# The last pass of a fused attention and expert network: the turn of h, the ranks, and expert 0's and 1's weights moved

### Which function is being tuned?

```python
# attention with keys and values pooled by 8, then a dense SiLU network; 4608 tokens of 512 numbers
x = _moe_ref(x=attention(q, k, v), w_in=w_in, w_out=w_out)        # 512 -> 2048 -> 512
# then each token with a positive skip score goes to the one expert with its largest logit
do_compute = x @ w_skip > 0                                        # 8 experts, 512 -> 1024 -> 512
out = x.copy()
xc = x[do_compute]
logits = xc @ w_gate
e_idx = np.argmax(logits, axis=1)
gate_w = softmax(logits)[np.arange(len(xc)), e_idx]
for e in range(8):
    mask = e_idx == e
    h = np.maximum(xc[mask] @ w1[e], 0.0)
    y[mask] = gate_w[mask, None] * (h @ w2[e])
out[do_compute] = xc + y
```

### What was edited?

Six things change. The turn of h's first half is issued after five products of the second half instead of eight. The ranks of a block are summed over its three tiles by TensorE in one group of PSUM, by seven products instead of two; VectorE's choose and find_place have fewer steps in a row, and the expert lists' ends are written after the places. VectorE makes the low parts of expert 0 between other work in the last block and its passage. Expert 1's loads are issued before the passage, and its first four high parts and first two low parts are made there. VectorE's copy of the token numbers, with its wait for GpSimd's last store, moves from the end of a tile to take_result of that tile. GpSimd clears e_kept.

```diff
                 store_y(NB - 2)
-                for i in range(2):
+                for i in range(4):
                     sp.wait_ge(lo_done, i + 1)
-                    load_piece(sp, 1, i)
+                    load_piece(sp, 1, FIRST_ORDER[i])
                 store_y(NB - 1)
+                for i in range(4, 7):
+                    sp.wait_ge(lo_done, i + 1)
+                    load_piece(sp, 1, FIRST_ORDER[i])
                 sp.wait_ge(ends_ready, 1)
...
                 def rank(b):
                     pe.wait_ge(mask_ready, b + 1)
                     after(pe, place_ready, b)
-                    for i, lhsT in enumerate((before, ones)):
-                        last = nc.tensor.matmul(p_t[:, i * BJ * NE:(i + 1) * BJ * NE], lhsT[:],
-                                                mask[:].rearrange("p j e -> p (j e)"), start=True, stop=True)
+                    nc.tensor.matmul(p_t[:, 0:(BJ + 1) * NE], before[:], mask[:].rearrange("p j e -> p (j e)"), start=True, stop=False)
+                    for j in range(BJ):
+                        for i in range(j + 1, BJ + 1):
+                            last = nc.tensor.matmul(p_t[:, i * NE:(i + 1) * NE], ones[:], mask[:, j, :], start=False,
+                                                    stop=j == BJ - 1)
                     last.then_inc(rank_ready, 1)
...
+                act.wait_ge(h_ready, LAST + 1)
+                for i in W1_PIECES:
+                    take_high(act, 1, i)
...
                         dve.wait_ge(s_last, BJ)
                         step(nc.vector.tensor_copy(score[:], p_last))
-                    step(nc.vector.tensor_scalar(active[:], score[:, :, 0], 0.0, None, ALU.is_gt))
                     step(nc.vector.tensor_reduce(best[:], logits, AX.X, ALU.max))
+                    nc.vector.tensor_scalar(active[:], score[:, :, 0], 0.0, None, ALU.is_gt)
+                    step(nc.vector.tensor_tensor(route[:], logits, top_logit, ALU.is_equal))
                     step(nc.vector.tensor_tensor(rows[b % 2][:, :, C_LOGIT:C_LOGIT + NE], logits, top_logit, ALU.subtract))
-                    step(nc.vector.tensor_tensor(route[:], logits, top_logit, ALU.is_equal))
                     step(nc.vector.tensor_tensor(route[:], route[:], descending[:].unsqueeze(1).to_broadcast([P, BJ, NE]), ALU.mult))
                     step(nc.vector.tensor_reduce(best[:], route[:], AX.X, ALU.max))
                     step(nc.vector.tensor_tensor(route[:], route[:], top_logit, ALU.is_equal))
+                    nc.vector.tensor_tensor(mask[:, 0:BJ, :], route[:], active[:].unsqueeze(2).to_broadcast([P, BJ, NE]), ALU.mult
+                                            ).then_inc(mask_ready, 1)
                     step(nc.vector.tensor_copy(rows[b % 2][:, :, C_TOKEN:C_TOKEN + 1], token[:].unsqueeze(2)))
                     step(nc.vector.tensor_scalar(token[:], token[:], float(BT), None, ALU.add))
-                    nc.vector.tensor_tensor(mask[:], route[:], active[:].unsqueeze(2).to_broadcast([P, BJ, NE]), ALU.mult
-                                            ).then_inc(mask_ready, 1)
+                    dve.wait_ge(mask_ready, b + 1)
+                    step(nc.vector.tensor_scalar(active[:], active[:], -NOWHERE, NOWHERE, ALU.mult, ALU.add))
 
                 def find_place(b):
                     dve.wait_ge(rank_ready, b + 1)
                     after(dve, scattered, 16 * BJ * b)
                     rank = p_t[:, 0:BJ * NE].rearrange("p (j e) -> p j e", e=NE)
-                    tile_sum = p_t[:, BJ * NE:2 * BJ * NE].rearrange("p (j e) -> p j e", e=NE)
-                    step(nc.vector.tensor_copy(base[:, 0, :], base[:, BJ, :]))
-                    for j in range(BJ):
-                        step(nc.vector.tensor_tensor(base[:, j + 1, :], tile_sum[:, j, :], base[:, j, :], ALU.add))
+                    step(nc.vector.tensor_tensor(route[:], rank, base[:].unsqueeze(1).to_broadcast([P, BJ, NE]), ALU.add))
+                    step(nc.vector.tensor_tensor(route[:], route[:], mask[:, 0:BJ, :], ALU.mult))
+                    step(nc.vector.tensor_reduce(place[:], route[:], AX.X, ALU.add))
+                    nc.vector.tensor_tensor(place_i[:], place[:], active[:], ALU.add).then_inc(place_ready, 1)
+                    step(nc.vector.tensor_tensor(base[:], p_t[:, BJ * NE:(BJ + 1) * NE], base[:], ALU.add))
                     if b == NB - 1:
-                        nc.vector.tensor_copy(ends[:], base[0:1, BJ, :]).then_inc(ends_ready, 1)
-                    step(nc.vector.tensor_tensor(route[:], rank, base[:, 0:BJ, :], ALU.add))
-                    step(nc.vector.tensor_tensor(route[:], route[:], mask[:], ALU.mult))
-                    step(nc.vector.tensor_reduce(place[:], route[:], AX.X, ALU.add))
-                    step(nc.vector.tensor_scalar(active[:], active[:], -NOWHERE, NOWHERE, ALU.mult, ALU.add))
-                    step(nc.vector.tensor_tensor(place[:], place[:], active[:], ALU.add))
-                    nc.vector.tensor_copy(place_i[:], place[:]).then_inc(place_ready, 1)
+                        nc.vector.tensor_copy(ends[:], base[0:1, :]).then_inc(ends_ready, 1)
...
+                        if b == NB - 1 and f >= 7:
+                            first_low(FIRST_ORDER[f - 7])
+                for i in FIRST_ORDER[3:5]:
                     first_low(i)
                 add_y(NB - 1)
+                for i in FIRST_ORDER[5:7]:
+                    first_low(i)
                 choose(NB - 1)
                 find_place(NB - 1)
                 count_tiles()
-                for i in range(2, NR):
-                    first_low(i)
+                first_low(FIRST_ORDER[7])
+                for i in range(2):
+                    dve.wait_ge(hi_done, i + 1)
+                    take_low(1, i).then_inc(lo_done, 1)
...
-            stored, sent = sem("e_stored"), Count(sem("e_sent"), 1)
+            stored, sent = sem("e_stored"), Count(sem("e_sent"), 2)
...
-                load_weights(1, range(2, NR))
+                sp.wait_ge(lo_done, NR)
+                load_piece(sp, 1, FIRST_ORDER[NR - 1])
...
-                            if half == 1 and n == 2 * DC:
+                            if half == 1 and n == DC + 1:
                                 transpose_h(0)
...
-                act.wait_ge(half_out, 16 * NB)
-                take_high(1, range(2))
                 high_xT(0)
                 act.wait_ge(e_rows_in, 16)
                 act.wait_ge(cleared, 3)
                 nc.scalar.activation(e_kept[:, 0, :], e_rows[:], ACT.Copy).then_inc(kept.sem, 1)
-                take_high(1, range(2, 4))
...
                 def take_result(i):
 
+                    sent.wait(dve, i)
+                    nc.vector.tensor_copy(token_i[:], e_kept[:, bass.ds((i + 2) % 2, 1), C_TOKEN:C_TOKEN + 1].rearrange("p a n -> p (a n)"))
                     y_ready.wait(dve, i + 1)
...
 
                     e_done.wait(dve, i + 1)
                     nc.vector.reduce_sum(gate[:], e8[:], AX.X).then_inc(g_chain, 1)
-                    dve.wait_ge(g_chain, 4 * i + 1)
+                    dve.wait_ge(g_chain, 3 * i + 1)
                     nc.vector.tensor_scalar(gate[:], gate[:], 1e-9, None, ALU.add).then_inc(g_chain, 1)
-                    dve.wait_ge(g_chain, 4 * i + 2)
+                    dve.wait_ge(g_chain, 3 * i + 2)
                     nc.vector.reciprocal(gate[:], gate[:]).then_inc(g_chain, 1)
-                    sent.wait(dve, i)
-                    nc.vector.tensor_copy(token_i[:], e_kept[:, bass.ds(i % 2, 1), C_TOKEN:C_TOKEN + 1].rearrange("p a n -> p (a n)")
-                                          ).then_inc(g_chain, 1)
-                    dve.wait_ge(g_chain, 4 * i + 4)
+                    dve.wait_ge(g_chain, 3 * i + 3)
 
                 nc.vector.memset(p_y[:], 0.0).then_inc(cleared, 1)
                 nc.vector.memset(gate[:], 0.0).then_inc(cleared, 1)
-                nc.vector.memset(e_kept[:], 0.0).then_inc(cleared, 1)
+                low_xT(0)
                 dve.wait_ge(cleared, 3)
-                low_xT(0)
-                take_lows(1, W1_PIECES)
+                take_lows(1, W1_PIECES[2:])
...
+                nc.gpsimd.memset(e_kept[:], 0.0).then_inc(cleared, 1)
```

More of the change, by code:

```diff
@@ L145, in network @@
     list_rows = mem.put("list_rows", [1, LIST], I32)
-    base = mem.put("base", [P, BJ + 1, NE])
+    base = mem.put("base", [P, NE])
     ends = mem.put("ends", [1, NE], I32)
@@ L203, in network @@
     route = route_mem.put("route", [P, BJ, NE])
-    mask = route_mem.put("mask", [P, BJ, NE])
+    mask = route_mem.put("mask", [P, BJ + 1, NE])
     best = route_mem.put("best", [P, BJ])
@@ L256, in load_piece, with take_high @@
                 sp.dma_start(e_raw[i][:].rearrange("p (t n) -> p t n", t=2), w2_v[e * DC + i - DC]).then_inc(e_in[i], 16)
+        def take_high(act, e, i):
+            act.wait_ge(e_in[i], 16 * e + 16)
+            nc.scalar.activation(ew[e % 2][0][i][:], e_raw[i][:], ACT.Copy).then_inc(hi_done, 1)
```

(11 more changed lines are left out.)

### What does the profiler show before the change?

One profiled execution on the slowest core, in us unless ns is written; L12 is line 12 of the kernel. 1 busy time (PEld: TensorE's weight loads), 2 busy tenths in 40 slices (PEclk: granted clock), 3 DMA queues, 4 the chain that ended last, 5 costly groups with the idle time before them and its releaser, 6 DMA issues. The chain is left out here.

```text
span 1423.2 us, 20252 instructions
## 1 busy us (share of the span) xinstructions
PE 1337.0 (94%) x7016; PEld 1149.5 (81%) x7016; DVE 741.9 (52%) x1767; ACT 503.6 (35%) x960; POOL 232.1 (16%) x210
## 2 busy tenths in 40 slices
PE   5689999999999999999999999999588999999897
PEld 4567888888888899999999999999476777777676
DVE  6565565554541135656676565676676222223743
ACT  3445454553553232121222212123274222223733
POOL 3543543412320110000000000000100000000000
PEclk9789999999999999999999999999789999999999
DMA  9626656445412382321022332121487111111721
GB/s 206 158 70 172 160 143 156 130 136 134 121 66 75 118 291 87 113 100 59 31 89 101 111 112 74 41 81 68 166 290 263 38 45 37 45 38 45 273 76 39
DMA packets 136032, 162.22 MB, mean 114 GB/s; under 512 B 45042, under 2 KB 90098, under 8 KB 135952
## 3 DMA queue, kind: packets, MB, share of 16 engines
q1 hardware_dynamic: 130832, 148.99, 34.2%
q0 software_dynamic: 5120, 12.19, 2.3%
HBM read 109.05 MB, written 56.98 MB: 117 GB/s over the span
## 5 line engine op out<-in xcount | busy, mean ns | idle before, releaser
L729 PE MATMUL p_h<-x_hi,win_hi 128*128 128x384 f32 x768 | 266.1, 347 | 0.0
L1175 DVE TENSOR_TENSOR g_lo<-g_full,g_hi 128x384 fp32r<-128x384 f32 x192 | 119.5, 623 | 276.9 <-ACT g_hi L1022 276.9
L729 PE MATMUL p_h<-x_hi,win_lo 128*128 128x384 f32 x768 | 260.3, 339 | 0.0
L729 PE MATMUL p_h<-x_lo,win_hi 128*128 128x384 f32 x768 | 259.4, 338 | 0.0
L1020 ACT ACTIVATE g_full<-p_h 128x384 f32<-128x384 f32 x192 | 94.0, 490 | 406.7 <-PE p_h L729 406.5
L759 PE MATMUL p_y<-wout_hi,g_hi 128*128 128x512 f32 x576 | 232.2, 403 | 0.0
L759 PE MATMUL p_y<-wout_hi,g_lo 128*128 128x512 f32 x576 | 227.5, 395 | 0.0
L759 PE MATMUL p_y<-wout_lo,g_hi 128*128 128x512 f32 x576 | 227.2, 394 | 0.0
L1654 PE MATMUL pe_y<-e,hT 128*128 128x512 f32 x672 | 173.6, 408 | 16.4 <-DVE hT L1739 16.4
L1269 DVE CUSTOM_DVE_ANT_0 product<-rows,w_score 128x512 f32<-128x512 f32 x297 | 186.8, 688 | 0.0
L1643 PE MATMUL pe_h<-e,exT 128*128 128x512 f32 x672 | 170.8, 403 | 2.0 <-DVE exT L1726 2.0
(11 more groups left out here) (163 smaller groups left out, 1430.9 us busy)
## 6 DMA issues: line engine op xcount, KB each, us to landing
e_raw<-in_moe_w SPq DMA_DIRECT2D x64, 512.0 KB, 5.1
xT_hi<-x_hi SPq DMA_DIRECT2D x24, 384.0 KB, 4.0
xT_lo<-x_lo SPq DMA_DIRECT2D x24, 384.0 KB, 4.7
y_half<-y_sb SPq DMA_DIRECT2D x12, 768.0 KB, 5.1
x_hi<-xT_hi SPq DMA_DIRECT2D x12, 768.0 KB, 6.2
x_lo<-xT_lo SPq DMA_DIRECT2D x12, 768.0 KB, 7.9
rows<-y_half SPq DMA_DIRECT2D x12, 768.0 KB, 4.6
out<-rows SPq DMA_DIRECT2D x12, 768.0 KB, 4.4
```

What stands on the lines that cost most here:

```text
L729: last = nc.tensor.matmul(p_h[s % 2][:, 0:BT], win[pw][:, slot, ch * P:(ch + 1) * P], x[px][:, ch, cols], start=ch == 0 and i == 0, stop=c ...
L1175: nc.vector.tensor_tensor(g[s % G_RING][1][:], g_full[s % 2][:], g[s % G_RING][0][:].bitcast(F32), ALU.subtract).then_inc(g_lo_done, 1)
```

### How fast was the old version?

| | |
|---|---|
| median of 3 runs | 1427.43 us |
| profiled execution | 1425.02 us |
| its span in the profile | 1423.2 us |
| mean granted TensorE clock | 0.975 |
| TensorE busy | 1337.0 us (94%) |
| VectorE busy | 741.9 us (52%) |
| ScalarE busy | 503.6 us (35%) |
| upper part's ranks in TensorE's stream | 574.9 to 1015.3 us |
| TensorE idle in the passage | 15.10 us ahead of 1031.32 us |
| products of the experts | from 1034.4 us on |

### Faster or slower?

Change in run time: -0.3%.

The changed kernel takes 1420.36 us (median of 8 runs, 1419.62 to 1421.04) against 1424.84 us for the kernel before in the same comparison; the ratio is 0.997, interval 0.9959 to 0.998. That is 4.5 us less. One of the eight runs of the kernel before took 3377.54 us; without it the median would be 1424.51. The profiled span falls by 4.6 us, from 1423.2 to 1418.6 us.

What follows compares the result with a forecast made beforehand. TensorE was taken to bound the kernel nearly everywhere the change acts, VectorE at short experts; -10 - 7 + 12 - 0.5 gave about -6 us, so 1421.5 us, range 1412 to 1430.

Steps and rivals of the forecast that it cites:

- The early turn of h: Long expert, ahead of the first product with w2: 0.47 us saved per tile over 22 or so tiles, 10 us less.
- The token copy's wait: Short experts, where VectorE sets the pace: removing the token copy's wait for GpSimd gives 7 us less.
- 4 us of wait: Short experts: two waits of the token copy, 4.1 us, lie ahead of VectorE's eight pieces; removing them gives 4 us.
- 3 us of clock: Short experts: products behind TensorE's gaps run at the lower clock; avoiding that gives about 3 us more.
- The rank products: Upper dense network, TensorE's stream without slack: five more products per block at 0.23 us, 11 blocks, 12 us more.
- narrower products might be cheaper: Rank products in the upper dense network: narrower ones may cost a little less than the 0.23 us each.
- a slower kernel: Rank products with hardly hidden weight loads, 0.38 us each, cost 21 us instead of 12; time 1431; slower by over 2%: 0.01.
- The passage: Between dense network and experts: shorter VectorE chain, slower rank products and emptier expert start sum to near nothing, 0.5 us less.
- VectorE's chain of small steps: In the passage: some nine small steps fewer, about 1.8 us shorter.
- the seven rank products, at the lower clock: In the passage: five more rank products than before, at the lower clock, give about 2 us back.
- the emptier start of the expert block: End of the passage: the expert block's emptier start saves some 0.5 us.

### Why was the prediction right?

**The outcome.** The change moved the time by only -4.5 us (1424.84 to 1420.36 us) because two edits that save about 17 us in the expert block stand against one that costs about 12 us in the stage before it. The cost is TensorE's: the ranks of a block of 384 tokens became seven small products instead of two, in a stream that has no idle time there. With the former two products and VectorE's former steps around them, and everything else changed, the kernel took 1408.38 us instead of 1420.36.

**The early turn of h: forecast 10 us less, measured 11.0 us.** In each tile (128 rows of an expert's list) TensorE turns the first half of h by four transposes, VectorE makes its low part, and TensorE waits for that ahead of its first product with w2. The forecast read 0.47 us lost there per tile, and argued that issuing the turn three products earlier (about 0.7 us) more than covers it. The tile fell from 12.97 to 12.48 us, and the turn alone took the kernel from 1424.56 to 1413.54 us. What mattered was to read the loss from start to start (0.82 us where such transposes otherwise hand over in 0.35 us). The printed idle time of 0.22 us is less than half of it: it counts only from the modelled end of the last transpose, and leaves out the overlap of one instruction with the next that is lost as well. From that figure alone the forecast would have been 5 us.

**The token copy's wait: forecast 7 us less, measured 7.35 us.** VectorE sets the pace where experts have one tile, and its copy of the token numbers waited there for GpSimd's store, ahead of eight weight pieces. Moved alone to take_result, where no wait for the store is left at these experts, it took the kernel to 1417.21 us; the gap of 3.17 us that TensorE had ahead of a tile's first product with w2 became 1.49 us. The forecast split the gain into 4 us of wait and 3 us of clock. Both parts show. Each of the two waits made its own tile and the one behind it longer; from one tile's first product with w2 to the next, the tiles with the wait fell from 16.35 and 16.53 us to 14.66 us each, 3.6 us in all, and those behind them, where the clock was low, from 15.72 and 16.06 to 14.49 and 14.65 us, 2.6 us in all. Together that is 6.2 us. In the traces another 0.6 us is a shorter extra time at the lower clock in the first tile, which the forecast did not have and the edit is not known to cause. Behind the 3.17 us gap four products took 2.04 us at a granted clock of 0.50, behind 1.49 us of idle 1.17 us at 1.00.

**The rank products: forecast 12 us more, measured 12.2 us.** Priced at 0.23 us each from the rows of two such products, they measured 0.22 us each, times five, times eleven blocks; the whole upper part is 12.7 us longer. That putting the former ranks back saved 12.0 us in the medians is a looser check, since it also holds 1 us of the passage and differences in the first tile and ahead of the first rank. The forecast allowed that narrower products might be cheaper; they are not. It also named a slower kernel with 0.38 us per product and 21 us in all, which 0.22 us rules out. Making six products of 8 columns into three of 24, 16 and 8 saved 0.66 us per block and took the kernel to 1410.83 us, so the price of such small products is per product, not per column. That it is the price of the weight load is likely, but no run takes the weight load apart from the rest of a product. The Trainium skill, page "TensorE: Matmul & The Clock Gate", section "LDWEIGHTS (loading the stationary operand)", says that a weight load takes its columns divided by 1.2 in ns, whatever the number of rows; by that an estimate for 128 columns is 107 ns. The trace agrees at a granted clock of 1.00, where records of 8 to 24 columns follow each other every 112 ns and each product is two of them. At 0.50, in the passage, they follow each other about every 0.21 us, which the rule does not have.

**The passage: forecast 0.5 us less, measured 1.0 us more.** This is the one term with the wrong sign, from 31.7 to 32.7 us. Its parts that were named came out: VectorE's chain of small steps is 1.8 us shorter, the seven rank products, at the lower clock, end 2.2 us later behind the mask, and the emptier start of the expert block gains 0.5 us. (With three wide products for six narrow ones the ranks end only 0.9 us later, and the passage took 31.4 us.) Three delays were not forecast, 1.1 us together. The scores are ready 0.2 us later behind VectorE's splits. From the last places to the load of the first rows it is 7.8 us instead of 7.3. From that load to the first transposes it is 6.1 instead of 5.7 us. The last place, SyncE's first list pads and the load of the first rows, before and then changed:

```profile
1018.18 0.17 DVE L1316 CAST place_i<-place 128x3 uint32<-128x3 f32 x1
1018.31 3.73 SPq L525 DMA_DIRECT2D lists<-pad_row  x4
1025.66 0.34 SPq L533 DMA_DIRECT2D e_rows<-lists  x1
...
1030.05 0.16 DVE L1323 TENSOR_TENSOR place_i<-place,active 128x3 uint32<-128x3 f32 x1
1031.57 4.17 SPq L532 DMA_DIRECT2D lists<-pad_row  x4
1037.99 0.34 SPq L540 DMA_DIRECT2D e_rows<-lists  x1
```

The second delay goes with the new order of VectorE's steps: the lists' ends are now written after the places, and the pads start 1.4 us behind the last place instead of together with it. It is 7.8 us in both kernels with that order and 7.2 to 7.3 us in all four with the former one. The other two go with the moved pieces (expert 0's splits and expert 1's loads): the way from the load to the transposes is 6.0 to 6.1 us in the three kernels that have them (SyncE takes 4.0 to 4.1 us there for the last four list pads, instead of 3.7 to 3.8), and 5.7 to 5.8 us in the three without. With the former ranks and steps and everything else changed, what the moved pieces lose (0.2 and 0.4 us) and what they gain (0.5 us) nearly cancel, and the passage took 31.7 us.

**The moved splits and loads: worth nothing that shows.** Expert 0's low parts were 6.9 us of VectorE's time in the passage before, but VectorE ended them at 1029.99 us and the block ended at about 1031 us anyway, behind SyncE's eighth list pad (issued until 1030.43 us) and the first rows' load. After the change VectorE waits 5 us at that point for the other engines. In the expert block the early turn alone gains 10.7 us and the token copy alone 6.5 us, both without the extra at the first tile; that is 17.2 us, and the changed kernel with these two and the moved pieces gains 16.9 us. So the pieces added no gain.

**The sum.** The terms add up to 5.5 us less, and the measured change is 4.5 us less. The traces give 17 us less in the experts, 12.7 us more in the upper part and 1.0 us more in the passage, so the terms are right and the passage, 1.5 us off, is the largest miss; the other 1.4 us fell ahead of the first rank, which the runs do not tie to the change. Without them it would be worth about 3 us. That the forecast time of 1421.5 us is only 1.1 us off is partly luck: it was counted from 1427.43 us, the median of three runs, and the median of eight is 1424.84 us.

### What carries over to other kernels?

Where TensorE's stream is full, count small products, not their columns: one of 8 to 24 columns with a 128 x 128 matrix costs the same (here 0.22 us), and work moved to TensorE from an engine with idle time is paid in full, in every block. Where sums over tiles are wanted, widen one product over all the places that take the same sum. The many narrow products did not pay in the passage either, where the delay alone counts: they ended 2.2 us later to save VectorE 1.8 us of small steps, and the wide ones 0.9 us later to save the same. When a hand-over between engines shows a small idle time in every tile, price it from start to start against the same hand-over without a wait, and move the producer earlier by more than that. A wait that stands ahead of a long stretch of another engine's work is worth moving even when its own engine is half idle. When two kernels are compared by stages, look whether the clock rose at the same product in both.

### What did the runs show of the hardware?

- A rank product (f32, with a 128 x 128 matrix) appears as two records with two weight loads, a transpose of 128 x 128 as one. Records of 8, 16 and 24 columns follow each other every 0.112 us at a granted clock of 1.00. In the passage, at a granted clock of 0.50, twelve of them took 2.71 us, where they took 1.48 us in the stream.
- The Trainium skill, the same page, section "Back-to-back issue gap", gives 131 ns per product of 512 columns as sustained spacing. Here it is otherwise: 17 products with w1 from 1130.59 to the transposes at 1134.54 us are 0.23 us each, at a granted clock of 1.00. The measurement decides.
- The first products of the expert block ran at the lower clock for different lengths: in six traces they took 1.4 to 2.9 us more than in later tiles. What sets this stays open.
- The early turn made a new wait, which costs nothing that shows: at one-tile experts the turn now stands ahead of ScalarE's Relu, which comes behind eight weight pieces. The changed kernel, TensorE in order of time:

```profile
1066.91 0.66 PE L1652 MATMUL pe_hT<-ident,h_act 128*128 128x128 f32 x4 [0.78 <-ACT h_act L1698]
1070.41 1.16 PE L1671 MATMUL pe_y<-e,hT 128*128 128x512 f32 x4 [0.78 <-DVE hT L1752]
1081.57 0.66 PE L1652 MATMUL pe_hT<-ident,h_act 128*128 128x128 f32 x4 [0.95 <-ACT h_act L1698]
1085.07 1.17 PE L1671 MATMUL pe_y<-e,hT 128*128 128x512 f32 x4 [0.77 <-DVE hT L1752]
```

  The idle time is split into two pieces, 0.95 and 0.77 us, but the interval from 1070.41 to 1085.07 us is 14.66 us, the same as with the token copy moved alone and one gap of 1.49 us: VectorE's pieces set it in both.
